# Attention of a two-stage mixture kernel with band blocks of 32 queries and inputs laid out before the launch, the band scores of a later pair standing between the transposes of probabilities and the turned rows

**Profiler page.** One profiled execution on the slowest core, in us unless ns is written; L12 is line 12 of the kernel. 1 busy time (PEld: TensorE's weight loads), 2 busy tenths in 40 slices (PEclk: granted clock), 3 DMA queues, 4 the chain that ended last, 5 costly groups with the idle time before them and its releaser, 6 DMA issues.

```text
span 850.3 us, 17504 instructions
## 1 busy us (share of the span) xinstructions
PE 813.9 (96%) x5514; PEld 700.7 (82%) x5515; DVE 405.9 (48%) x765; ACT 304.5 (36%) x661; POOL 455.5 (54%) x481
## 2 busy tenths in 40 slices
PE   5999998499999999999999999999999999999995
PEld 5778776478888888888789999989989989998985
DVE  4888886755545554555452333333333232233221
ACT  4676765022343223332233323223324233323221
POOL 6999997279888467865555214214224223213222
PEclk9999999599999999999999999999999999999998
DMA  7889974376766446654441002002002001000000
GB/s 172 215 207 225 220 183 110 69 237 213 223 198 198 129 150 208 191 164 139 133 162 38 1 1 75 1 0 76 1 1 75 0 0 42 32 0 25 12 1 38
DMA packets 108455, 88.51 MB, mean 104 GB/s; under 512 B 66368, under 2 KB 80192, under 8 KB 108416
## 3 DMA queue, kind: packets, MB, share of 16 engines
q10 hardware_dynamic: 23040, 41.95, 16.0%
q1 hardware_dynamic: 81936, 34.67, 15.7%
q0 software_dynamic: 3440, 11.38, 4.1%
HBM read 72.87 MB, written 15.10 MB: 103 GB/s over the span
## 4 chain that ended last, share of the span: by engine, by line
PE 85%; POOL 7%; DVE 3%; issue 2%; DMA 1%; ACT 1%; SPq 0%; ACTq 0%; DVEq 0%; POOLq 0%
PE tp L1386 11%; PE tp L1388 11%; PE tp L1387 11%; PE pt L1388 5%; PE pt L1387 5%; PE pt L1386 5%; POOL wts L523 4%; PE xo L1386 4%; PE xo L1388 4%; PE xo L1387 4%; PE sc L1387 3%; PE sc L1388 3%; PE sc L1386 3%; PE sc L1214 2%; POOL xg L611 2%
## 5 line engine op out<-in xcount | busy, mean ns | idle before, releaser
L646 POOL TENSOR_TENSOR act_s<-act_f,act_s 128x384 fp32r<-128x384 f32 x96 | 97.4, 1018 | 278.0 <-ACT act_s L858 277.9
L523 POOL TENSOR_TENSOR wts<-stage,wts 128x512 fp32r<-128x512 f32 x144 | 185.0, 1306 | 66.3 <-ACT wts L735 65.3
L735 ACT CAST wts<-stage 128x512 fp32r<-128x512 f32 x144 | 88.8, 621 | 197.4 <-DMA stage<-in_moe_w 99.4
L1386 PE MATMUL tp<-x2T,wts 128*128 128x384 f32 x384 | 130.7, 340 | 0.0
L856 ACT ACTIVATE clamped<-clamped,mhalf 128x384 f32<-128x384 f32 x96 | 59.2, 617 | 198.1 <-DVE clamped L1162 198.1
L1388 PE MATMUL tp<-x2T,wts 128*128 128x384 f32 x384 | 128.8, 336 | 0.0
L1387 PE MATMUL tp<-x2T,wts 128*128 128x384 f32 x384 | 128.7, 335 | 0.0
L1162 DVE TENSOR_SCALAR clamped<-tp 128x384 f32<-128x384 f32 x96 | 53.5, 557 | 149.4 <-PE tp L1388 149.4
L1166 DVE SCALAR_TENSOR_TENSOR act_f<-tp,clamped 128x384 f32<-128x384 f32 x96 | 53.5, 558 | 66.3 <-ACT clamped L856 66.3
L1388 PE MATMUL pt<-wts,act_s 128*128 128x512 f32 x192 | 75.3, 392 | 0.0
L1387 PE MATMUL pt<-wts,act_s 128*128 128x512 f32 x192 | 75.1, 391 | 0.0
(11 more groups left out here) (204 smaller groups left out, 1463.5 us busy)
## 6 DMA issues: line engine op xcount, KB each, us to landing
stage<-in_moe_w ACTq DMA_DIRECT2D x128, 256.0 KB, 3.1
y_rows<-xg SPq DMA_DIRECT2D x21, 260.0 KB, 3.4
x<-y_rows SPq DMA_DIRECT2D x6, 780.0 KB, 4.4
qn<-in_q SPq DMA_DIRECT2D x32, 144.0 KB, 3.7
kn<-in_k SPq DMA_DIRECT2D x32, 144.0 KB, 4.6
v<-in_v SPq DMA_DIRECT2D x16, 288.0 KB
x_nat<-xb SPq DMA_DIRECT2D x16, 288.0 KB, 3.2
stage<-in_moe_w_in ACTq DMA_DIRECT2D x16, 256.0 KB, 2.8
```

What stands on the lines that cost most here:

```text
L523: pool.tensor_tensor(wts[:, par, 1, cols], stage[:, n % STG, :], wts[:, par, 0, cols], ALU.subtract).then_inc(lo_done, 1)
L646: pool.tensor_tensor(act_s[f % 4][:, 1, :], act_f[f % 4][:], act_s[f % 4][:, 0, :], ALU.subtract).then_inc(act_lo, 1)
L735: act.copy(wts[:, par, 0, n * CH:(n + 1) * CH], stage[:, n % STG, :]).then_inc(hi_done, 1)
L1386: pe.matmul(o, stationary(0), moving(0), start=start, stop=False)
```

**Timings so far.**

| what | value |
|---|---|
| time, median of 3 runs | 851.41 us (850.39 to 853.34) |
| span of the profiled execution | 850.3 us |
| TensorE busy over the span | 813.9 us (96%) |
| 80 to 100 us: busy TensorE, VectorE, ScalarE, GpSimd | 19.98, 17.48, 13.32, 19.28 us of 20.00 |
| 80 to 100 us: granted TensorE clock | 1.00 |
| 80 to 100 us: DMA engines' share, rate | 0.91, 227 GB/s |
| 140 to 160 us: TensorE busy, granted clock | 8.14 us of 20.00, 0.65 |

**Computes.**

```python
def sm_attn(qq, kk, vv):
    s = scale * np.matmul(qq, kk.transpose(0, 1, 3, 2))
    s = s - np.max(s, axis=-1, keepdims=True)
    a = np.exp(s)
    a = a / (np.sum(a, axis=-1, keepdims=True) + 1e-09)
    return np.matmul(a, vv)
# q, k, v: (4, 8, 576, 64) float32, factor 4
q_d = q.reshape(B, H, Sd, factor, D).mean(axis=3)        # k_d and v_d alike
out_up = np.repeat(sm_attn(q_d, k_d, v_d), factor, axis=2)
mask = np.abs(pos[:, None] - pos[None, :]) < factor
scores = np.where(mask, scale * np.matmul(q, k.transpose(0, 1, 3, 2)), -1000000000.0)
...                                                       # softmax of scores: attn
x = out_up + np.matmul(attn, v)                           # 2304 rows of 512
# then: the best of 8 experts for each row (relu(x @ w1) @ w2, times its gate),
# then (piecewise quadratic of y @ w_in) @ w_out
```

**Modification.** Everything in the attention stage is rebuilt. The host hands over q and k already turned, with the two heads' features on 128 partitions and four zero columns on either side of the keys, and v already cut into windows; so the 12 transposes of q and k in each pair and their three copies are gone. A band block has 32 queries and a window of 40 keys, four blocks fill the 128 partitions, and one bank holds a pair's 9 x 40 columns of scores. The matmuls of the band scores go from 18 to 36 of 40 columns, and those of the band values from 18 to 36 of 32 columns. Probabilities stand in blocks of 64 columns, two of which are turned by one transpose: five transposes in place of nine. VectorE pools q and k in one operation; GpSimd no longer pools q. Softmax operations take a pair's whole band at once. TensorE's order in a pair becomes: turns of band and pooled probabilities, band scores of the pair two ahead, turned rows of the pair before, pooled scores of the pair two ahead, band values, pooled values, gate logits of the pair before. The core of the diff:

```diff
@@ -38,18 +38,19 @@
 TQ = 96
 NT = S // TQ
 HT = NT // 2
-BQ = 64
-NB = S // BQ
-W = 72
-FIRST = 5
-LB = 3
+BQ = 32
+NB = S // (2 * BQ)
+W = BQ + 2 * FACTOR
+WS = 64
+NU = (NB + 1) // 2
+HALF = (NU, NB - NU)
+KAT = S + FACTOR
 CQ = 48
+QW = 64
...
     phase = at[0]
 
     at[0] = phase - 2 * NCH * CH * 4
-    qn = [sb(f"qn{i}", [TQ, NT, 2 * D]) for i in range(2)]
-    kn = [sb(f"kn{i}", [TQ, NT, 2 * D]) for i in range(2)]
-    vw = [sb(f"vw{i}", [W, NB, 2 * D]) for i in range(2)]
+    qk = [sb(f"qk{i}", [P, 2 * KAT]) for i in range(2)]
+    qT, kT = [t[:, 0:S] for t in qk], [t[:, S:] for t in qk]
+    qkd = [sb(f"qkd{i}", [P, 2, G + QW - CQ]) for i in range(2)]
+    qd, kd = [t[:, 0, :] for t in qkd], [t[:, 1, 0:G] for t in qkd]
+    vw = [sb(f"vw{i}", [P, NU, 2, 2 * D]) for i in range(2)]
...
-    qT, kT = [t[:, 0:S] for t in qk], [t[:, S:2 * S] for t in qk]
-    q2 = sb("q2", [P, G, 2])
-    qd = [sb(f"qd{i}", [P, G + BQ - CQ]) for i in range(2)]
-    kd = [sb(f"kd{i}", [P, G]) for i in range(2)]
-    prob = [sb(f"prob{i}", [P, NB, W + 1]) for i in range(2)]
+    prob = [sb(f"prob{i}", [P, 2 * NU, WS]) for i in range(2)]
     pool_prob = [sb(f"pool_prob{i}", [P, PC, G]) for i in range(2)]
-    probT = [sb(f"probT{g}", [W, LB * P]) for g in range(NB // LB)]
-    pool_probT = [sb(f"pool_probT{g}", [GH, PC * P]) for g in range(2)]
-    pool_cols = sb("pool_cols", [P, G])
-    x_cols = sb("x_cols", [P, S])
+    turned = sb("turned", [P, NU * P + 2 * PC * P])
+    probT = turned[:, 0:NU * P]
+    pool_probT = [turned[0:GH, (NU + PC * kc) * P:(NU + PC * kc + PC) * P] for kc in range(2)]
+    pool_cols = sb("pool_cols", [P, 2 * NU, BQ // 2])
+    x_cols = [sb(f"x_cols{i}", [P, 2 * NU * 2 * BQ]) for i in range(2)]
     nmax = [sb(f"nmax{i}", [P, NB]) for i in range(2)]
     pmax = [sb(f"pmax{i}", [P, PC]) for i in range(2)]
     pnmax = [sb(f"pnmax{i}", [P, PC]) for i in range(2)]
...
+        def load_qk(n, par):
+            sp.dma_start(qk[par][:], qk_in[bass.ds(n, 1), :, :].rearrange("o p s -> (o p) s")).then_inc(qk_loaded[par], 16)
+
+        def load_v(n, par):
+            for e in range(2):
+                sp.dma_start(vw[par][WS * e:WS * e + W, 0:HALF[e], :, :].rearrange("w u g c -> w (u g c)"),
+                             v_in[bass.ds(n, 1), e, :, 0:HALF[e] * 2 * 2 * D].rearrange("o w c -> (o w) c")).then_inc(v_loaded[par], 16)
...
+        def next_qk(n, par):
+            hold(sp, sc_full, n - 1)
+            hold(sp, pooled_qk, n - 1)
+            load_qk(n, par)
...
-            for h in range(2):
-                local, blocks, n = part(m, par, h)
-                pool.wait_ge(nmax_done, 2 * m + h + 1)
-                pool.tensor_tensor(local, local, nmax[par][:, blocks].unsqueeze(2).to_broadcast([P, n, W]),
-                                   ALU.subtract).then_inc(sub_done, 1)
+            local = prob[par][:, 0:NB, 0:W]
+            pool.wait_ge(nmax_done, m + 1)
+            pool.tensor_tensor(local, local, nmax[par][:].unsqueeze(2).to_broadcast([P, NB, W]), ALU.subtract).then_inc(sub_done, 1)
 
         def normalize_local(m, par):
+            local = prob[par][:, 0:NB, 0:W]
             pool.wait_ge(rden_done, m + 1)
-            for h in range(2):
-                local, blocks, n = part(m, par, h)
-                pool.tensor_tensor(local, local, rden[par][:, blocks].unsqueeze(2).to_broadcast([P, n, W]),
-                                   ALU.mult).then_inc(norm_done, 1)
+            pool.tensor_tensor(local, local, rden[par][:].unsqueeze(2).to_broadcast([P, NB, W]), ALU.mult).then_inc(norm_done, 1)
 
         def normalize_pooled(m, par):
             pool.wait_ge(rpden_done, m + 1)
...
+        def band(m, par):
+            part = prob[par][:, 0:NB, 0:W]
+            if not (isinstance(m, int) and m < 2):
+                dve.wait_ge(pp_full, 2 * m - 3)
+            hold(dve, sc_full, m + 1)
+            dve.tensor_tensor(part, sc[par][:, 0:NB * W].rearrange("p (t w) -> p t w", w=W), mask[:], ALU.add).then_inc(band_done, 1)
+            dve.wait_ge(band_done, m + 1)
+            dve.tensor_reduce(nmax[par][:], part, AX, ALU.max).then_inc(nmax_done, 1)
 
         def pooled_max(m, par):
...
+        def take_local(m):
+            dve.wait_ge(lt_full, m + 1)
+            dve.tensor_copy(probT[:, 0:(NU - 1) * P], tr[0][:, 0:(NU - 1) * P]).then_inc(local_turned, 1)
+
+        def add_pooled(m, par):
             dve.wait_ge(pool_cols_done, m + 1)
-            dve.tensor_tensor(x_cols[:, lo:hi].rearrange("c (g r) -> c g r", r=FACTOR),
-                              xo[h][:, 0:hi - lo].rearrange("c (g r) -> c g r", r=FACTOR),
-                              pool_cols[:, lo // FACTOR:hi // FACTOR].unsqueeze(2).to_broadcast([P, (hi - lo) // FACTOR, FACTOR]),
-                              ALU.add).then_inc(xo_evac, 1)
+            for e in range(2):
+                n = HALF[e]
+                dve.tensor_tensor(x_cols[par][:].rearrange("c (u e g r) -> c u e g r", e=2, g=BQ // 2, r=FACTOR)[:, 0:n, e],
+                                  xo[e][:, 0:n * 2 * BQ].rearrange("c (u g r) -> c u g r", g=BQ // 2, r=FACTOR),
+                                  pool_cols[:, e:2 * n:2, :].unsqueeze(3).to_broadcast([P, n, BQ // 2, FACTOR]),
+                                  ALU.add).then_inc(xo_evac, 1)
...
                 pe.transpose(bank[:, 0:P], ident[:], ident[:])
 
-        pe.wait_ge(consts_ready, 11)
-
-        def turn_qk(m, par, k2):
-            pe.wait_ge(qk_loaded[par], 64 * (k2 + 1))
-            for u in range(3):
-                if isinstance(m, int) and m < 3:
-                    if m > 0:
-                        pe.wait_ge(tp_evac, 3 * m - 2 + u)
-                elif u == 1:
-                    pe.wait_ge(rows_evac, 2 * m - 4)
-                else:
-                    pe.wait_ge(turned_act, 3 * m - (6, 0, 7)[u])
-                for i in range(LQ):
-                    t = LQ * u + i
-                    e = pe.transpose(tr[u][:, i * TQ:(i + 1) * TQ], (qn, kn)[t // NT][par][:, t % NT, :], ident[0:TQ, 0:TQ])
-                e.then_inc(tp_full, 1)
-
-        def local_scores(m, par, h):
+        pe.wait_ge(clear_done, 8)
+
+        def local_scores(m, par, k2):
+            hold(pe, qk_loaded[par], 16 * (k2 + 1))
+            if not (isinstance(m, int) and m < 2):
+                hold(pe, band_done, m - 1)
+            for t in range(NB):
+                for g in range(2):
+                    for hh in range(2):
+                        at = BQ * (2 * t + g)
+                        e = pe.matmul(sc[par][BQ * (2 * hh + g):BQ * (2 * hh + g) + BQ, t * W:(t + 1) * W], qT[par][D * hh:D * hh + D, at:at + BQ],
+                                      kT[par][D * hh:D * hh + D, at:at + W], start=True, stop=True)
+            e.then_inc(sc_full, 1)
+
+        def pooled_scores(m, par):
+            hold(pe, pooled_qk, m + 1)
             if not (isinstance(m, int) and m == 0):
...
-            for u in range(NB // LB):
-                if ahead:
-                    pe.wait_ge(tp_evac, 3 * m + 7 + u)
-                elif u == 1:
-                    pe.wait_ge(rows_evac, 2 * m)
-                else:
-                    pe.wait_ge(turned_act, 3 * m - (0, 0, 1)[u])
-                pe.wait_ge(norm_done, 2 * m + 1 + (u > 0))
-                for c in range(LB):
-                    e = pe.transpose(tr[u][0:W, c * P:(c + 1) * P], prob[par][:, LB * u + c, 0:W], ident[:])
-                e.then_inc(lt_full, 1)
-
-        def turn_pooled(m, par, rows):
+        def turn_block(into, par, u):
+            return pe.transpose(into, prob[par][:, 2 * u:2 * u + 2, :].rearrange("p t w -> p (t w)"), ident[:])
+
+        def turn_local(m, par):
+            pe.wait_ge(norm_done, m + 1)
+            if not (isinstance(m, int) and m == 0):
+                pe.wait_ge(rows_evac, 2 * m - 1)
+            for u in range(NU - 1):
+                e = turn_block(tr[0][:, u * P:(u + 1) * P], par, u)
+            e.then_inc(lt_full, 1)
+
+        def turn_pooled(m, par):
             pe.wait_ge(pnorm_done, m + 1)
+            if not (isinstance(m, int) and m == 0):
+                pe.wait_ge(rows_evac, 2 * m)
+            turn_block(tr[1][:, 0:P], par, NU - 1)
...
-                if kc == 0:
-                    pe.wait_ge(turned_act, 3 * m + 1)
-                elif rows:
-                    pe.wait_ge(rows_evac, 2 * m + 1)
-                else:
-                    pe.wait_ge(turned_dve, 2 * m + 1)
+                if kc == 1 and not (isinstance(m, int) and m == 0):
+                    pe.wait_ge(pooled_turned, 2 * m)
                 for c in range(PC):
-                    e = pe.transpose(tr[(2, 0)[kc]][0:GH, c * P:(c + 1) * P], pool_prob[par][:, c, kc * GH:(kc + 1) * GH], ident[:])
+                    at = (c + 1 - kc) * P
+                    e = pe.transpose(tr[1 + kc][0:GH, at:at + P], pool_prob[par][:, c, kc * GH:(kc + 1) * GH], ident[:])
                 e.then_inc(pp_full, 1)
 
```

(320 more changed lines are left out.)

138 lines of the change are left out of this document (41 added, 97 removed).

**Outcome.** New time over old: 1.0045, so close to no change.

The changed kernel took 854.41 us (median of 17 runs, 851.92 to 858.53), the kernel before 850.56 us in the runs beside it (849.19 to 853.34). The ratio is 1.0045, with a 95% interval of 1.0033 to 1.0057: slower by 0.45%, where 837 us had been forecast. The profiled execution of the changed kernel took 857.0 us, with a span of 855.2 us, so it lies somewhat above the median.

A forecast was written before the change was run, and what follows sets the result against it. TensorE's own work was taken to bound each attention pair: 0.8 us less in 13 pairs, 10 us, plus 4 us at the start, a gain of 14 us reaching the end nearly whole: 837 us, 825 to 852 in 8 of 10 cases.

The forecast's parts named there:

- The step that failed: Attention pair: TensorE's work sets its length; about 0.86 us less leaves about 7.4 us, from 8.23 us.
- no longer stand near a pair's length: GpSimd in an attention pair: loses q's pooling (1.08 us) and one of each two halved band operations, so no longer nearly full.
- The start: Start of the attention, up to the first turn of probabilities at 17.70 us: estimated 4 us less without turning q and k.
- The turns of q and k: TensorE in an attention pair: the turns of q and k go, saving 1.14 us.
- a line from 144 down to 64 columns: TensorE's band matmuls: 40 columns cost 48 ns, 32 columns 43; scores 1.75 us, values 1.55, a loss of 0.82 per pair.
- The way named for the other side: TensorE's band matmuls cost 67 to 71 ns each, 4.97 us together; pair grows 0.8 us, kernel about 858 us; slower 0.13.

**Why the prediction was wrong.**

**The main cause of the measured time is a ring of waits between GpSimd and ScalarE.** (A ring here is a path of waits that comes back to where it began.) In each pair of the changed kernel GpSimd makes the low half of a weight chunk, which waits for ScalarE's cast of that chunk; only behind it come GpSimd's two normalizations, a sum of v and the subtraction of the maxima; the exponentials wait for that subtraction, and behind them on ScalarE stand the pooled exponentials, two copies, the turned rows and the next cast. From the low half's start at 82.02 us to the exponentials at 86.37 us are 4.35 us, from there to the next low half at 90.57 us another 4.20: together 8.55 us. Each pair in the middle of the attention took that, although TensorE had 6.41 us of work in it and GpSimd 5.55. With GpSimd's low half alone put at the end of its pair, the kernel took 832.36 us in place of 854.41, 0.979 of the kernel before; with ScalarE's cast alone put at the front of its pair, 832.04 us. The two edits share nothing but the ring that they open.

**The step that failed.** The prediction added up what each engine would have to do in a pair, found TensorE the longest with about 7.4 us, and took that for the pair's length; the pair took 8.55 us. The waits between GpSimd and ScalarE were in that sum at nothing, without a reason. The diff moves the chunk's low half from the end of GpSimd's pair to ahead of the normalizations (in lines that the core of the diff does not print) and leaves the cast late on ScalarE, and the prediction did not follow the waits around these two engines. It said that GpSimd, nearly full before, would no longer stand near a pair's length. By busy time that is so, 5.55 of 8.55 us, but GpSimd's waits held the pair.

**What was right.** The start was forecast 4 us shorter; the first normalization of band probabilities on GpSimd came 6.0 us earlier and the second 7.7. The turns of q and k are gone, and every engine's busy time in a pair fell. With the ring opened, the forecast of 837 us would have been 5 us too high, not 17 too low; but part of that nearness would have been luck. With GpSimd's low half at the end of its pair, the pairs in the middle took 6.46 us where 7.4 were forecast, and two early pairs, in which TensorE stood still, took 9.63 and 12.54.

**What was mis-sized.** Small matmuls were priced along a line from 144 down to 64 columns: 48 ns for 40 columns, 43 ns for 32. The 36 band scores were to take 1.75 us, the 36 band values 1.55; their weight loads passed in 0.74 and 1.34 us, 21 and 37 ns per matmul. So even the pair of 7.4 us was too long by a microsecond: with the ring opened at GpSimd's end it took 6.46 us, with TensorE busy for 6.11 of 6.50.

**The way named for the other side** was matmuls of 32 and 40 columns at the price of 64 and 72, 67 to 71 ns, and 858 us by them. The time came near that, but for another reason: the small matmuls were cheaper than either price.

**Why it is slower, and not just no faster.** A pair of 8.55 us against 8.23 costs 0.32 us, about 4 us in 13 pairs, which the shorter start alone would have paid for. Three early pairs of the profiled execution took that lead away. Counted by the starts of the normalizations, the pair from the second to the third took 10.48 us in place of 6.88; in it GpSimd waited 2.1 us for a transfer of v and 2.7 us for the first cast, and with the low half at the end of GpSimd's pair it took 6.20. In two later pairs TensorE stood still for 2.7 and 2.1 us within a group of matmuls, with the granted clock at 0.50 (1.2 GHz) behind; these two took 5.7 us more than two pairs of 8.55. So a lead of 7.7 us at the second normalization became a delay of 3.1 us at the eighth and 5.0 us at the fourteenth.

How much of the 0.45% the two stalls make is not shown. They are also there when the ring is open (2.1 and 2.7 us in the trace with the low half at the end), so the ring does not make them, and that execution took 829.63 us with them. With TensorE's loop written out, one execution without such stalls still took 855.42 us, the median being 860.11. What makes the stalls stays open too. In the trace of the changed kernel a transfer of an instruction queue falls at about the time of each (between 29 and 30 and between 53 and 54 us), and the loop's second and third pass show none until 126 us, which would fit a first fetch of the loop's instructions. But others, between 34 and 35, 40 and 41, and 46 and 47 us, have no stall beside them, and with the loop written out ten came between 70 and 126 us with no such stall.

**What was ruled out.** With the band scores put behind the turned rows, as TensorE's order had them before, the kernel took 854.41 us as well, with most pairs at 8.55 us: with the ring closed, TensorE's order does not set the time.

**What to carry to other kernels.**

When a change takes work off every engine, the longest of them no longer need be the bound: follow one item around the engines, in each engine's own order, until the path comes back to where it began, and compare the length of that ring with the fullest engine. A side job (here a weight chunk handed from ScalarE to GpSimd) must not stand late on the engine that sends it and early on the one that receives it: here it was enough to put its receiving end last in GpSimd's pair, or its sending end first in ScalarE's. In the profile such a ring shows as a chain that runs past the busiest engine and comes back to the same instruction at a fixed interval, with two engines each idle for the other once in every turn.

**What the runs showed of the hardware.**

Matmuls on different parts of TensorE's array followed each other faster than the prediction's 48 and 43 ns each (two records): the band scores, on 64 rows and 32 columns of the array each and four column strips in turn, passed their 72 weight loads in 0.74 us, 10.3 ns apart on the mean at a granted clock of 1.00, and the band values, on 40 rows and 64 columns, 72 in 1.34 us, 18.6 ns apart. The Trainium skill, "TensorE: Matmul & The Clock Gate", section "Wait — 56ns, not 53.3ns?", says that the start-to-start time never drops below about 25 ns however few the columns. The trace of this case does not agree for such groups: both went below 25 ns. The Trainium skill, "TensorE: Matmul & The Clock Gate", section "The mechanism", says that matmuls at different tile positions overlap, with starts some 4 ns apart. The trace agrees that they come closer than 25 ns, but neither group came to 4.

Behind the two stalls of TensorE, 2.72 and 2.12 us long, the granted clock stood at 0.50, from 33 to 35 and from 57 to 59 us; in the pair from 83.26 to 91.81 us, in which TensorE's longest gap was 1.45 us, it was 1.00.
